# Moving the whole inverse, its correction and two dense pieces inside the turn of a fused delta-rule and expert kernel

**Profile.** One profiled execution on the slowest core, in us unless ns is written; L12 is line 12 of the kernel. 1 busy time (PEld: TensorE's weight loads), 2 busy tenths in 40 slices (PEclk: granted clock), 3 DMA queues, 4 the chain that ended last, 5 costly groups with the idle time before them and its releaser, 6 DMA issues.

```text
span 849.9 us, 29622 instructions
## 1 busy us (share of the span) xinstructions
PE 812.1 (96%) x11998; PEld 672.2 (79%) x11999; DVE 481.9 (57%) x909; ACT 341.2 (40%) x631; POOL 316.5 (37%) x365
## 2 busy tenths in 40 slices
PE   6799989999999999999999999999899999999995
PEld 2465557788778877887788779898799889998994
DVE  2787866765876587658756631558353334533331
ACT  1455554544654465446545532242322224222220
POOL 5466544444445444544453000930222222222221
PEclk9999999999999999999999999999999999999998
DMA  8445312210232022112211020143611110111111
GB/s 269 142 125 144 89 45 54 55 44 20 66 104 59 22 64 81 44 36 50 81 34 35 21 64 14 38 168 112 270 48 38 38 46 28 46 37 46 37 37 31
DMA packets 55914, 59.12 MB, mean 70 GB/s; under 512 B 28408, under 2 KB 48136, under 8 KB 54896
## 3 DMA queue, kind: packets, MB, share of 16 engines
q1 hardware_dynamic: 52272, 46.92, 18.8%
q0 software_dynamic: 3520, 10.44, 4.0%
HBM read 42.37 MB, written 10.63 MB: 62 GB/s over the span
## 4 chain that ended last, share of the span: by engine, by line
PE 85%; DVE 4%; POOL 3%; ACT 3%; issue 3%; DMA 1%; SPq 0%; ACTq 0%; DVEq 0%; POOLq 0%
PE banks L1660 23%; PE banks L1823 13%; PE banks L1839 13%; PE banks L1678 11%; PE banks L1623 3%; PE banks L1462 3%; PE banks L1856 3%; PE banks L1603 2%; PE banks L1507 2%; PE banks L1580 2%; PE banks L1591 1%; PE banks L1448 1%; PE banks L1723 1%; PE banks L1793 1%; PE banks L1569 1%
## 5 line engine op out<-in xcount | busy, mean ns | idle before, releaser
L1660 PE MATMUL banks<-xr,w12r 128*128 128x512 f32 x864 | 217.7, 402 | 0.9 <-DVE xr L1084 0.9
L1660 PEld LDWEIGHTS banks<-xr,w12r 128*128 128x128 f32 x864 | 158.2, 189 | 36.7 <-issue 1.6
L1823 PE MATMUL banks<-experts,xsr 128*128 (+1 forms) x486 | 120.2, 400 | 1.2 <-DVE xsr L1246 1.2
L1839 PE MATMUL banks<-experts,hTr 128*128 (+1 forms) x624 | 116.1, 341 | 1.5 <-DVE hTr L1348 1.5
L1678 PE MATMUL banks<-kept,hr 128*128 128x392 f32 x576 | 111.5, 346 | 0.0
L624 POOL TENSOR_TENSOR nm<-am,planes_sb 128x256 f16<-128x256 f32 x48 | 38.5, 802 | 192.7 <-DVE xfin L1037 185.9
L1839 PEld LDWEIGHTS banks<-experts,hTr 128*128 128x128 f32 x624 | 108.4, 188 | 1.8 <-issue 1.7
L1823 PEld LDWEIGHTS banks<-experts,xsr 128*128 128x128 f32 x486 | 89.2, 188 | 20.9 <-DVE xsr L1246 1.4
L1678 PEld LDWEIGHTS banks<-kept,hr 128*128 128x128 f32 x576 | 101.0, 188 | 2.2
L748 ACT ACTIVATE inv<-banks 128x512 f16<-128x512 f32 x96 | 57.2, 596 | 81.7 <-PE banks L1507 52.1
L1015 DVE STREAM_TRANSPOSE corr<-picked 128x512 f16<-128x512 f16 x96 | 68.3, 712 | 3.3
(11 more groups left out here) (184 smaller groups left out, 1251.9 us busy)
## 6 DMA issues: line engine op xcount, KB each, us to landing
raw<-in_moe_w SPq DMA_DIRECT2D x6, 1536.0 KB, 9.5
kq<-in_qT SPq DMA_DIRECT2D x24, 256.0 KB, 2.7
kept_rows<-rows SPq DMA_DIRECT2D x7, 770.0 KB, 4.4
vals<-in_v SPq DMA_DIRECT2D x25, 192.0 KB, 2.8
kraw<-in_k SPq DMA_DIRECT2D x24, 192.0 KB, 2.5
w3T<-in_w3T SPq DMA_DIRECT2D x8, 512.0 KB, 5.1
w<-in_w SPq DMA_DIRECT2D x8, 384.0 KB, 4.2
xT<-yT SPq DMA_DIRECT2D x96, 32.0 KB, 1.9
```

Of the source, the lines that this page charges most:

```text
L1660: last = mm(psum[:, UP + w, :], w12r[:, p, w, k, j * P:(j + 1) * P], xr[:, r, k, :], start=(k == 0 and p == r), stop=(k == KT - 1 and p == 1))
L1823: last = mm(psum[:, f, :], xsr[:, w, p, k, :], experts[:, bass.ds(slot * (2 * WE) + at, FF // 2)], start=(k == 0 and p == r), stop=(k == K ...
L1839: last = mm(psum[:, 4 + w, 0:DM], hTr[:, p, k, :], experts[:, bass.ds(slot * (2 * WE) + at, DM)], start=(k == 0 and p == r), stop=(k == FT ...
```

**Timings so far.**

| what | value |
|---|---|
| time, median of 3 (lowest to highest) | 852.25 us (851.9 to 852.52) |
| the profiled execution, its span | 851.73 us, 849.9 us |
| TensorE matmuls busy | 812.1 us, 96% of the span |
| VectorE, ScalarE, GpSimd busy | 481.9, 341.2, 316.5 us |
| granted TensorE clock, mean | 0.991 |
| share of TensorE in the chain that ended last | 85% |
| a dense piece of a turn after the sixth (9 matmuls) | 2.33 us |

**Reference program.**

```python
for t in range(S):                                   # 4 x 8 heads, S = 768, D = 48
    y[:, :, t] = np.einsum('bhd,bhde->bhe', q[:, :, t], state)
    v_old = np.einsum('bhde,bhd->bhe', state, kt)
    state = state + bt[:, :, :, None] * np.einsum('bhd,bhe->bhde', kt, vt - v_old)
...
h = (x @ w1) * (x @ w2) @ w3                         # 3072 x 384 -> 1024 -> 1024
x = h @ w_out                                        # -> 384
...
e = argmax(x @ w_gate + modality_bias[modality_id])  # 8 experts
out = gate * (relu(x @ w1[e]) @ w2[e])
```

**Modification.**

`whole_x` gets its own place in PSUM, the upper half of the `YS` banks, and so follows `whole_t` at once; `first_pair` of the next unit goes ahead of both. `errors` and `final`, with `take_error` and `take_T` on VectorE, each go one place sooner in the turn. `dense(u, 4)` goes behind the told values, the pairs and the step, on all three engines; on VectorE it now also lies between `take_change` and `turn_first`.

```diff
+        side = psum[:, YS:YS + 2, HH * R:2 * HH * R]
+
+        def side_of(g):
+            at = HH * R + g % HH * R
+            return psum[:, YS + g // HH, at:at + R]
...
             def take_whole_x(u):
 
                 act.wait_ge(q["whole_x_done"], u + 1)
-                nc.scalar.activation(flat_sides(inv[:, u % 2, 0]), back, ACT.Copy).then_inc(x_taken[LV + 1], 1)
+                nc.scalar.activation(flat_sides(inv[:, u % 2, 0]), side, ACT.Copy).then_inc(x_taken[LV + 1], 1)
...
@@ ScalarE, turn(u)
                 if live(u - 1):
+                    take_whole_x(u - 1)
                     take_whole_t(u - 1)
                 dense(u, 0)
                 if live(u):
                     take_right(u, 2)
-                if live(u - 1):
-                    take_whole_x(u - 1)
-                if live(u):
                     take_x(u, 2)
...
                 dense(u, 3)
-                dense(u, 4)
                 if 0 <= u - 1 <= UNITS:
                     take_told(u - 1)
                 if live(u):
                     take_x(u, 5)
                 if 0 <= u - 1 <= UNITS:
                     take_y(u - 1)
+                dense(u, 4)
                 dense(u, 5)
...
@@ VectorE, turn(u)
                     pick_part(u, 2)
-                dense(u, 1)
                 if live(u - 1):
                     take_error(u - 1)
+                dense(u, 1)
                 if live(u):
                     pick_part(u, 3)
+                if live(u - 1):
+                    take_T(u - 1)
                 dense(u, 2)
                 if live(u + 1):
                     take_scores(u + 1, 0)
                     take_scores(u + 1, 1)
-                if live(u - 1):
-                    take_T(u - 1)
                 if live(u):
                     pick_part(u, 4)
                 dense(u, 3)
-                dense(u, 4)
                 if live(u):
                     last_part(u)
+                if 0 <= u - 1 <= UNITS:
+                    take_change(u - 1)
+                dense(u, 4)
                 if live(u + 1):
                     turn_first(u + 1)
-                if 0 <= u - 1 <= UNITS:
-                    take_change(u - 1)
                 dense(u, 5)
...
@@ TensorE, first_pair
-                since(pe, x_taken[4], u)
+                since(pe, x_taken[LV], u)
...
@@ TensorE, whole_x
-                pe.wait_ge(q["whole_t_taken"], u + 1)
+                since(pe, q["y_taken"], u)
+                since(pe, q["state_ready"], u)
...
-                            last = mm(back_of(g)[crossed(x, o)], corr[rows_of(x), u % 2, LV % 2, g, :],
+                            last = mm(side_of(g)[crossed(x, o)], corr[rows_of(x), u % 2, LV % 2, g, :],
...
@@ TensorE, errors
-                pe.wait_ge(x_taken[LV + 1], u + 1)
+                pe.wait_ge(q["whole_t_taken"], u + 1)
...
@@ TensorE, past_values
                 pe.wait_ge(q["scores_taken"], 2 * min(d + 2, UNITS))
+                pe.wait_ge(x_taken[LV + 1], min(d + 1, UNITS))
...
@@ TensorE, turn(u)
                 step = 0 <= u - 1 <= UNITS
+                if live(u):
+                    first_pair(u)
                 if live(u - 1):
                     whole_t(u - 1)
-                if live(u):
-                    first_pair(u)
+                    whole_x(u - 1)
                 dense(u, 0)
                 if step:
                     past_values(u - 1)
-                if live(u - 1):
-                    whole_x(u - 1)
                 if live(u):
                     next_pair(u, 2)
+                if live(u - 1):
+                    errors(u - 1)
                 dense(u, 1)
                 if live(u + 1):
                     key_transposes(u + 1)
-                if live(u - 1):
-                    errors(u - 1)
                 if live(u):
                     next_pair(u, 3)
+                if live(u - 1):
+                    final(u - 1)
                 dense(u, 2)
                 if live(u + 1):
                     scores(u + 1)
-                if live(u - 1):
-                    final(u - 1)
                 if live(u):
                     next_pair(u, 4)
                 dense(u, 3)
-                dense(u, 4)
                 if step:
                     told_values(u - 1)
                 if live(u):
...
                     questions(u - 1)
                     answers(u - 1)
                     changes(u - 1)
+                dense(u, 4)
                 dense(u, 5)
```

**Effect.** Slower: a run takes 0.78% more time than it did.

The changed kernel took 859.53 us (median of 6 runs, 856.98 to 861.18) beside 852.32 us for the kernel before (849.81 to 852.97): a ratio of 1.0078, 95% interval 1.0062 to 1.0094. It is slower, and by more than the forecast 855 us; the range ended at 858.5.

A forecast was written before the change was run, and what follows sets the result against it. TensorE, busy 96% of the span, was taken to set the end, so only its waits in the first 130 us could change. Losses of 6.4 us less 3.0 us given back made about +3 us: 855 us, range 850.5 to 858.5.

The forecast's parts named there:

- The two losses: New TensorE idle time in the fold turns, at the first pair and the left product, together +6.4 us.
- The first pair behind state's change: Fold turns: 3.9 us chain against two pieces of 3.16 us, with hand-overs 4.4 us idle in all.
- The term for turn 4: Share of the first pair's idle time in turn 4, where a fold ends too: 1.7 us.
- The left product's wait: Fold turns: scores' takes, mask and transpose end about 0.4 us after a 1.58 us piece; 2 us in five turns.
- the credit of 3.0 us: Time given back on TensorE: 2.5 us of two existing waits and about 0.5 us at the group boundaries.
- the two existing waits: TensorE's early waits for VectorE's masked parts, 5.1 us, and the rest of the values, 3.3 us; 2.5 us given back.
- The group boundaries: Waits at the boundaries between groups, said to give back about 0.5 us.
- The later turns: Late turns: moved orders keep slack, about 0.4 us remaining beside a 2.33 us dense piece; no change in time.
- The strongest way to the other side: Early turns: sooner squares, sums and rest hide the split chain; most of 8.4 us waits falls, about 849 us; faster, chance 0.22.
- the split chain: State's change, ScalarE's take and split, VectorE's split and transpose ahead of the first pair: together 3.9 us.

**Why the prediction was right in direction and wrong in size.**

**The main cause stands.** The change is slower because the fourth dense piece lies behind the step also in turns 1 to 5, where a piece is four fold products of 1.58 us together and, in turns 1 to 4, holds a weight split. With the piece back at its old place in the turns up to 5 alone, VectorE's order around it with it, and all else of the change kept, the kernel took 850.9 us against 859.53 us, and became 0.26% faster than the kernel before (interval 0.16% to 0.35%).

**The two losses were foreseen, and their sizes held.** The first pair behind state's change, the answers' take, the split and the transpose was put at 0.9 us in three turns and 1.7 us in turn 4; measured were 0.90, 0.90, 0.91 and 0.96 us, 3.7 us against 4.4. The term for turn 4 was too large: VectorE's split took 0.96 us there and not 1.28, and the two pieces behind the step were ten fold products (3.56 us) and not eight (3.16 us). The left product's wait was put at 0.4 us in five turns; measured were 0.41 to 0.43 us in each, 2.1 us against 2.0. With VectorE's transpose put back ahead of the split, the first four waits vanished and the time fell to 855.55 us, 4.0 us less. A fifth wait of this kind, 0.94 us behind the fourth piece of turn 0, was not in the sum.

**The step that failed is the credit of 3.0 us.** It was said that 2.5 us of the two existing waits and 0.5 us at the group boundaries would come back. The wait for VectorE's masked parts did fall from 5.1 to 4.4 us and that for the rest of the values from 3.3 to 2.3 us, but the moved operations brought new ones of their own: `final` waits seven times for the correction's take that now stands close before it, 1.1 us, and `past_values` waits once for the whole inverse's take, 1.0 us, in turn 6, which has no dense piece to hide it. The group boundaries went from 0.9 to 1.0 us. The credit was nil: in the fold turns TensorE was idle 5.6 us longer, and the two foreseen waits alone are 5.8 us of that. The wait for the masked parts even rose there, from 0.6 to 1.2 us. The largest part of the first wait was known to lie in turn 0, where 1.34 and 1.80 us stand in both kernels, and giving a share of it back had no row behind it.

**What the sum left out.** In the fold turns TensorE was also busy 2.5 us longer for the same products (89.64 against 87.19 us). Part of it is the clock. Windows around the end of the fold turns, of the kernel before (bounds, length and the busy time of TensorE, its weight loads, VectorE, ScalarE and GpSimd; then TensorE's granted clock as a share of full speed, the DMA share and GB/s):

```profile
120.00:124.00 4.00, 1.91 (x97) 1.51 (x96) 2.46 (x7) 2.66 (x7) 2.46 (x3) 1.00 0.16 32
124.00:128.00 4.00, 3.36 (x55) 2.67 (x56) 3.97 (x8) 3.71 (x8) 0.22 (x1) 0.53 0.02 4
```

And of the changed kernel:

```profile
120.00:124.00 4.00, 2.10 (x121) 1.77 (x118) 1.03 (x2) 0.98 (x2) 3.84 (x5) 1.00 0.01 4
124.00:128.00 4.00, 3.71 (x18) 2.17 (x18) 1.18 (x2) 0.66 (x2) 0.85 (x2) 0.69 0.26 80
...
132.00:136.00 4.00, 1.94 (x84) 1.33 (x75) 3.08 (x7) 3.15 (x7) 2.05 (x3) 0.97 0.01 4
136.00:140.00 4.00, 3.91 (x25) 3.01 (x25) 3.41 (x6) 1.02 (x2) 0.00 (x0) 0.60 0.07 12
```

TensorE around the two falls in the changed kernel, and under the fall in the kernel before (its last row):

```profile
124.28 0.38 PE L1619 MATMUL banks<-rest,kb 64*48 64x48 f32 x11 [1.70 <-issue]
124.59 5.25 PE L1629 MATMUL banks<-wo_x,w3T 128*128 128x392 f32 x10
...
136.73 3.44 PE L1666 MATMUL banks<-xr,w12r 128*128 128x512 f32 x9
```

```profile
126.64 4.21 PE L1660 MATMUL banks<-xr,w12r 128*128 128x512 f32 x9
```

In both, the clock falls to its lower level, 1.2 GHz, after a stretch in which TensorE was busy about half the time. The Trainium skill, in "TensorE: Matmul & The Clock Gate", Part 1: The HAM clock gate, says that the gate is set by how busy the array was of late; the windows agree (1.91 and 2.10 us busy of 4 before each first fall). Before, it falls once here; after, twice, the first time under the last ten fold instructions, which took 5.25 us where the ten of turn 4 took 3.56. So 1.7 us of the fold turns' loss are clock; it followed a stop of 1.70 us in `changes`, against 1.31 us at the same line before. Part of this is only moved from one stage to the next: before, the fall lay under the first nine products of the dense layers (4.21 us), which took 3.44 us in the changed kernel. The rest of the 2.5 us was not taken apart.

The opening was 2.1 us longer. 0.6 us of that lie before the first pair of unit 0 (17.78 against 17.18 us), ahead of anything that the change moves. Another 1.5 us lie between unit 0's left product and the first fold product (30.26 to 34.00 us, against 29.67 to 31.90): the fourth piece of turn 0 now stands there with 1.02 us, and behind it the fifth wait of 0.94 us. How much of the 2.1 us is the change is not shown, since two kernels with the same order up to turn 5 (the changed one with the fourth piece put back up to turn 5, and in all turns) took 33.0 and 34.4 us for the opening.

**The later turns were put at no change, and gained 1.6 us.** TensorE's idle time there fell from 5.5 to 4.0 us: five waits of the next pairs of 0.19 to 0.30 us are gone, among others. With the whole inverse and the correction moved alone the later turns took 440.0 us, with the dense piece moved alone 438.0, before 433.3, with both 431.7. The 438.0 us hold 6.0 us of stops without a releaser, and say nothing of the order's waits. The 440.0 us hold 2.05 us of them and 3.8 us of waits for ScalarE and VectorE, and these show what the prediction did not see, that the first part depends on the second: with the whole inverse moved alone, ScalarE waited 1.56 us at one group's beginning for the answers to land, with a pair's take behind it, and TensorE 1.65 us for that; with the step one piece sooner as well, this wait was gone.

**The strongest way to the other side**, that squares, sums and rest would come sooner and hide the split chain, did not happen: the rest's wait gave back 1.0 us.

**What stays open.** Stops of 0.2 to 1.7 us in the midst of a line's equal small products, for which no row names a releaser, stand in every one of the six kernels: in `answers` and `changes` once or twice, but eight times (7.4 us) with the dense piece moved alone, and in four other lines of small products seven times (0.3 to 1.1 us). They are 21 in the six profiled executions, and the traces show two things that all 21 share. Each ends 1.2 to 1.6 us after a packet of 16 KB on the queue that the page calls "q8 instruction" has landed, where such packets come about 6 us apart. And in TensorE's list, counted with its weight loads and its sequencer's instructions, all 21 stand at the same place modulo 256. So these are waits of TensorE for its own instructions, by the traces; no run was made to move them, and why most such places of the list pass without a stop stays open. Which products stand at these places changes with the order of the work, so a part of any difference of this size between two orders may be theirs. They do not explain the loss of the fold turns: there they are 1.95 us in the kernel before and 1.70 us in the changed one.

**What to carry to other kernels.**

In a software-pipelined loop whose filler differs by phase, cost a reordering once for each phase: the same two pieces were 4.7 us of dense products late (twice 2.33) and 3.2 us of fold products early (twice 1.58), and only the early ones were shorter than the chain of 3.9 us that they had to hide. An operation that another engine waits for must not stand behind bulk work in an in-order list; putting one 0.70 us transpose back ahead of a split was worth 4.0 us. And do not credit a shrinking wait that lies where nothing is at hand to fill it, nor judge the parts of a reordering one at a time: with the whole inverse moved alone the later turns held 3.8 us of waits that both parts together did not have. Before a loss is put down to an order, look what it is made of: with the dense piece moved alone the later turns lost 4.7 us, and stops for TensorE's own instructions, which fell there by the count of the list, were 6.0 us.

**What was not expected of the hardware.**

- Stops of TensorE without a releaser inside one line's equal small products: 1.70 us after 21 of 32 in the changed kernel, 1.42 us after 23 of 32 with the dense piece moved alone, 1.31 us after 20 of 32 in the kernel before. All 21 in the six kernels stand at one place modulo 256 in TensorE's list of instructions and end 1.2 to 1.6 us after a 16 KB packet of the instruction queue has landed: an idle stretch of an engine can be a wait for its own instructions, and the profile names no releaser for it.
- ScalarE's table loads took 1.28 us each, two around one exponential of 0.23 us, and with the whole inverse and correction moved alone they reached TensorE's path as 0.62 and 0.63 us. The Trainium skill gives, in "ScalarE: Activation LUTs", What ACT_TABLE_LOAD costs, 1283 ns for the load, which the rows match, and a drain of about 1380 ns beside it, which the rows do not show: the exponential starts 0.02 us after the load's end.
- The granted clock fell to half behind a stop of 1.70 us, and the ten fold instructions after it took 5.25 us and not 3.56: in its stage, the dearest stop of the changed kernel cost its own length about twice. With the dense piece moved alone, nine products behind a stop of 1.42 us took 3.74 us where nine took 2.35 just before it. Not every stop is followed so: behind the 1.31 us of the kernel before, six fold instructions took 2.24 us, against 2.14 for the six ahead of it.
